# Reordering the prolog of a fused attention and two-FFN kernel

**Trace summary.** How to read it: one execution, slowest core, us unless ns; L and a number is a source line. 1 busy time by engine, 2 the same in 40 slices (tenths; PEclk the granted TensorE clock), 3 DMA queues, 4 the chain that set the end, 5 groups by cost and what they waited for, 6 DMA issues and landing times.

```text
span 855.1 us, 13219 instructions
## 1 busy us (share of the span) xinstructions
PE 837.7 (98%) x5602; PEld 792.5 (93%) x5602; DVE 415.2 (49%) x804; ACT 268.7 (31%) x425; POOL 0.7 (0%) x6
## 2 busy tenths in 40 slices
PE   6699999999999999999999999999999999999998
PEld 6699999999999999999999999999999999999997
DVE  5768546526635554624546433433444443443333
ACT  5444332214312332212334323323333333333222
POOL 0000000000000000000000000000000000000000
PEclk9999999999999999999999999999999999999999
DMA  6623031012011112211443011011011011000100
GB/s 212 204 95 132 13 100 38 14 62 74 14 62 38 38 36 77 87 38 64 127 135 107 1 38 38 0 38 38 1 38 38 1 37 38 1 1 1 38 1 37
DMA packets 21210, 45.93 MB, mean 54 GB/s; under 512 B 2208, under 2 KB 2208, under 8 KB 21152
## 3 DMA queue, kind: packets, MB, share of 16 engines
q1 hardware_dynamic: 20720, 44.31, 15.7%
q10 hardware_dynamic: 432, 0.79, 0.2%
HBM read 35.65 MB, written 9.44 MB: 53 GB/s over the span
## 4 chain that ended last, share of the span: by engine, by line
PE 93%; DVE 3%; ACT 2%; issue 1%; DMA 1%; ACTq 0%; DVEq 0%
PE y_ps L359 46%; PE h_ps L334 15%; PE h_ps L332 15%; PE h_ps L333 15%; PE att_ps L306 1%; PE att_ps L276 1%; DVE pt L586 1%; DMA w_raw<-k_blocks 1%; ACT w_hi L459 0%; DVE w_lo L618 0%; DVE w_lo L625 0%; DVE g_lo L646 0%; ACT L518 0%; ACT gate_sb L443 0%; DVE prob L565 0%
## 5 line engine op out<-in xcount | busy, mean ns | idle before, releaser
L332 PE MATMUL h_ps<-x_hi,w_hi 128*128 128x384 f32 x768 | 257.7, 336 | 2.2 <-ACT gate_sb L477 2.2
L334 PE MATMUL h_ps<-x_hi,w_lo 128*128 128x384 f32 x768 | 257.9, 336 | 0.0
L333 PE MATMUL h_ps<-x_lo,w_hi 128*128 128x384 f32 x768 | 257.2, 335 | 0.0
L633 DVE TENSOR_SCALAR gate_sb<-h_ps 128x384 f32<-128x384 f32 x96 | 53.5, 558 | 203.8 <-PE h_ps L334 203.8
L332 PEld LDWEIGHTS h_ps<-x_hi,w_hi 128*128 128x128 f32 x768 | 144.2, 188 | 6.7 <-issue 2.5
L333 PEld LDWEIGHTS h_ps<-x_lo,w_hi 128*128 128x128 f32 x768 | 144.2, 188 | 4.1
L334 PEld LDWEIGHTS h_ps<-x_hi,w_lo 128*128 128x128 f32 x768 | 144.1, 188 | 0.0
L359 PE MATMUL y_ps<-g_hi,w_hi 128*128 128x384 f32 x384 | 131.0, 341 | 4.9 <-DVE g_lo L646 4.9
L477 ACT ACTIVATE gate_sb<-h_ps 128x384 f32<-128x384 f32 x96 | 47.2, 492 | 269.0 <-PE h_ps L334 259.1
L359 PE MATMUL y_ps<-g_lo,w_hi 128*128 128x384 f32 x384 | 128.9, 336 | 0.0
L359 PE MATMUL y_ps<-g_hi,w_lo 128*128 128x384 f32 x384 | 128.8, 336 | 0.0
(11 more groups left out here) (71 smaller groups left out, 531.3 us busy)
## 6 DMA issues: line engine op xcount, KB each, us to landing
w_raw<-w_in SPq DMA_DIRECT2D x32, 256.0 KB, 2.8
w_raw<-w_out SPq DMA_DIRECT2D x32, 256.0 KB, 3.0
scratch<-y_sb SPq DMA_DIRECT2D x6, 768.0 KB, 4.1
att_in<-scratch SPq DMA_DIRECT2D x6, 768.0 KB, 4.4
att_in<-q_blocks SPq DMA_DIRECT2D x16, 256.0 KB, 3.9
att_in<-v_blocks SPq DMA_DIRECT2D x16, 256.0 KB, 2.8
att_in<-k_blocks SPq DMA_DIRECT2D x15, 256.0 KB, 4.3
out<-y_sb SPq DMA_DIRECT2D x5, 768.0 KB, 3.6
```

The source lines that it names most:

```text
L332: pe.matmul(bank, a_hi, b_hi, start=(k == 0), stop=False)
L333: pe.matmul(bank, a_hi, b_lo, start=False, stop=False)
L334: mm = pe.matmul(bank, a_lo, b_hi, start=False, stop=(k == KD - 1))
L633: dve.tensor_scalar(u_sb[:, b, :], h_ps[:, b, 0:TOK], -1.0, 1.0, ALU.max, ALU.min).then_inc(clip_made, 1)
```

**Starting point.**

| what | before |
|---|---|
| median time | 856.79 us |
| profiled execution: its time, its span | 856.87 us, 855.1 us |
| TensorE (PE) busy | 837.7 us, 98% of the span |
| VectorE (DVE), ScalarE (ACT) busy | 415.2 us, 268.7 us |
| first product of tile 0 begins | 21.66 us |
| granted TensorE clock, 0 to 21.6 us, 21.6 to 35 us, 35 to 65 us, 65 to 85 us | 0.92, 0.99, 0.95, 1.00 |
| chain that ended last: PE, DVE, ACT | 93%, 3%, 2% |

**Task.**

```python
def _attn_ref(q, k, v):                      # (4, 8, 576, 64), chunks of 64 tokens
    scores = scale * np.matmul(q_c, k_c.transpose(0, 1, 2, 4, 3))
    scores = scores - np.max(scores, axis=-1, keepdims=True)
    attn = np.exp(scores)
    attn = attn / (np.sum(attn, axis=-1, keepdims=True) + 1e-09)
    return np.matmul(attn, v_c)
def _moe_ref(x, w_in, w_out):
    h = x @ w_in
    return (h * np.tanh(softplus(h))) @ w_out          # softplus(h) = h above 20
def _moe2_ref(x, w_in, w_out):
    h = x @ w_in
    g = np.where(h >= 1, h, np.where(h <= -1, 0.0, (h + 1) ** 2 / 4))
    return g @ w_out
```

**Patch.** The order of several queues changes, and one copy moves to another engine. In the prolog the three exponentials come first on ScalarE, TensorE turns the next block's probabilities ahead of a block's values, and block 2's turned probabilities are copied by ScalarE and VectorE, a half each. The first product of chunk 0 runs pass by pass, so the pass with the low part of x comes last. Blocks 1 and 2 swap their PSUM banks. Block 3's softmax and the split of weights 3 move from the prolog into tile 0, and tile 0's sections are at chunks 4, 7 and 10. Twelve idle matmuls (`keep_busy(6)`) go. The queue of SyncE is not changed.

```diff
+FIRST_SECTIONS = (4, 7, 10)
...
-                       gate_sb[:, 2 * D:3 * D], y_ps[:, 2:4, :], 1)
+                       gate_sb[:, 2 * D:3 * D], h_ps[:, :, :], 1)
...
-                      gate_sb[:, 4 * D:5 * D], gate_sb[:, 5 * D:6 * D], h_ps[:, :, :], 2)
+                      gate_sb[:, 4 * D:5 * D], gate_sb[:, 5 * D:6 * D], y_ps[:, 2:4, :], 2)
...
@@ TensorE
+            def very_first_product():
+
+                pe.wait_ge(w_first, 1)
+                pe.wait_ge(x_hi_made, SUB)
+                pe.wait_ge(x_split, SUB - 1)
+                for n, (w, x) in enumerate(((w_hi, x_hi), (w_lo, x_hi), (w_hi, x_lo))):
+                    if n == 2:
+                        pe.wait_ge(x_split, SUB)
+                    for k in range(KD):
+                        mm = pe.matmul(h_ps[:, 0, 0:TOK], w[:, 0, P * k:P * k + P], x[:, TOK * k:TOK * k + TOK],
+                                       start=(n == 0 and k == 0), stop=(n == 2 and k == KD - 1))
+                mm.then_inc(h_done, 1)
...
-                    if layer == 0 and not last and s in SECTIONS:
-                        a = SUB * (T + 1) + SECTIONS.index(s)
+                    sections = FIRST_SECTIONS if first else SECTIONS
+                    if layer == 0 and not last and s in sections:
+                        a = SUB * (T + 1) + sections.index(s)
...
             turn_probs(0, home)
+            turn_probs(1, second)
             pe.wait_ge(v_in, 16)
             values(0, home)
-            turn_probs(1, second)
+            turn_probs(2, third)
             pe.wait_ge(v_in_1, 16)
             values(1, second)
-            turn_probs(2, third)
+            pe.wait_ge(x_split, 1)
+            home_scores(SUB)
             pe.wait_ge(v_in_2, 16)
             values(2, third)
-            pe.wait_ge(x_split, 1)
-            home_scores(SUB)
-            keep_busy(6)
-            pe.wait_ge(x_split, SUB)
-            for s in range(LEAD):
+            very_first_product()
+            for s in range(1, LEAD):
...
@@ ScalarE
+                    if layer == 0 and first and s == 0:
+                        split_weights(0, W_AHEAD - 1)
+                    if layer == 0 and first and s == 2:
+                        act.preload_act_table_set(EXP_SET)
+                        softmax_exp(SUB)
+                        act.preload_act_table_set(GATE_SET)
                     if layer == 0 and first and s + W_AHEAD < CHUNKS:
                         split_weights(0, s + W_AHEAD)
...
             softmax_exp(1, second)
+            softmax_exp(2, third)
             spread_turned(0, home)
-            softmax_exp(2, third)
+            split_weights(0, 1)
+            spread_turned(1, second)
             round_block(0, 0, 0, home)
-            spread_turned(1, second)
-            split_weights(0, 1)
+            spread_turned(2, third, parts=(0,))
             round_block(1, 0, 1, second)
-            spread_turned(2, third)
             round_block(2, 0, 2, third)
+            act.preload_act_table_set(GATE_SET)
             split_weights(0, 2)
-            softmax_exp(SUB)
-            act.preload_act_table_set(GATE_SET)
-            split_weights(0, 3)
...
@@ VectorE
+                    if layer == 0 and first and s == 1:
+                        rest_of_first_weights(W_AHEAD - 1, 0)
+                        rest_of_first_weights(W_AHEAD - 1, 1)
+                        rest_of_weights(0, W_AHEAD)
+                    if layer == 0 and first and s == 2:
+                        softmax_max(SUB)
+                    if layer == 0 and first and s == 3:
+                        softmax_norm(SUB)
+                        turn_probs(SUB, 0)
+                    if layer == 0 and first and s == 4:
+                        turn_probs(SUB, 1)
...
-                    if layer == 0 and first and s + W_AHEAD < CHUNKS:
+                    if layer == 0 and first and s > 0 and s + W_AHEAD < CHUNKS:
                         rest_of_weights(0, s + W_AHEAD)
...
             softmax_norm(1, second)
+            softmax_norm(2, third)
             rest_of_first_weights(0, 0)
-            softmax_norm(2, third)
             rest_of_block(0, 0, 0, home)
-            rest_of_first_weights(1, 0)
+            spread_turned(2, third)
             rest_of_block(1, 0, 1, second)
             rest_of_block(2, 0, 2, third)
+            rest_of_first_weights(1, 0)
+            rest_of_first_weights(0, 1)
             rest_of_first_weights(2, 0)
-            rest_of_first_weights(0, 1)
             rest_of_first_weights(1, 1)
-            softmax_max(SUB)
             rest_of_first_weights(2, 1)
-            softmax_norm(SUB)
-            rest_of_first_weights(3, 0)
-            rest_of_first_weights(3, 1)
-            turn_probs(SUB, 0)
-            turn_probs(SUB, 1)
             tile(0, 0, first=True)
```

More of the change, by code:

```diff
@@ L173, in attention_then_two_ffns @@
         pt_by_act = sem("pt_by_act")
+        pt_by_dve = sem("pt_by_dve")
         pt_made = sem("pt_made")
@@ L299, in values @@
                     pe.wait_ge(pt_by_act, a + 1)
+                    if a == 2:
+                        pe.wait_ge(pt_by_dve, 1)
                 else:
@@ L437, in softmax_exp, with spread_turned @@
                 act.activation(at.prob, at.prob, ACT.Exp, scale=SCALE).then_inc(exp_made, 1)
-            def spread_turned(a, at):
+            def spread_turned(a, at, parts=(0, 1)):
                 act.wait_ge(pt_done, a + 1)
-                for c in range(2):
+                for c in parts:
                     move = act.copy(at.pt[HD * c:HD * c + HD].rearrange("p e r q -> p (e r q)"),
@@ L501, in tile @@
                 for s in range(CHUNKS):
-                    attend = layer == 0 and not last and s - LEAD in SECTIONS
+                    sections = FIRST_SECTIONS if layer == 0 and first else SECTIONS
+                    attend = layer == 0 and not last and s - LEAD in sections
                     if layer == 0:
@@ L511, in tile @@
                     if attend:
-                        u = SECTIONS.index(s - LEAD)
+                        u = sections.index(s - LEAD)
                         a = SUB * (T + 1) + u
@@ L589, in turn_probs, with spread_turned @@
                     turn.then_inc(pt_made, 1)
+            def spread_turned(a, at):
+                dve.wait_ge(pt_done, a + 1)
+                dve.tensor_copy(at.pt[HD:P].rearrange("p e r q -> p (e r) q"),
+                                at.ps[HD:P, 1, :].rearrange("p (g q) -> p g q", q=HD)).then_inc(pt_by_dve, 1)
             def rest_of_block(a, T, u, at=home):
@@ L675, in tile @@
                         empty_y(T - 1, 0 if first else layer)
-                    if attend and s - LEAD in SECTIONS:
-                        u = SECTIONS.index(s - LEAD)
+                    if layer == 0 and first and s == 1:
[9 more added lines that the diff above has]
+                        turn_probs(SUB, 1)
+                    if attend and s - LEAD in sections:
+                        u = sections.index(s - LEAD)
                         a = SUB * (T + 1) + u
@@ L682, in tile @@
                         rest_of_block(a, T + 1, u)
-                    if attend and s - LEAD - 1 in SECTIONS:
-                        a = SUB * (T + 1) + SECTIONS.index(s - LEAD - 1) + 1
+                    if attend and s - LEAD - 1 in sections:
+                        a = SUB * (T + 1) + sections.index(s - LEAD - 1) + 1
                         if a < BLOCKS:
@@ L687, in tile @@
                             turn_probs(a, 0)
-                    if attend and s - LEAD - 2 in SECTIONS:
-                        a = SUB * (T + 1) + SECTIONS.index(s - LEAD - 2) + 1
+                    if attend and s - LEAD - 2 in sections:
+                        a = SUB * (T + 1) + sections.index(s - LEAD - 2) + 1
                         if a < BLOCKS:
```

**After the run.** New time over old: 1.0094, so slower.

The changed kernel takes 865.43 us (median of six runs, 863.48 to 866.75) against 856.92 us for the kernel before in the same runs: 8.5 us slower, ratio 1.0094 with a 95% interval of 1.0079 to 1.0110. The profiled execution took 865.0 us, its span 863.2 us (before: 856.87 and 855.1).

What follows compares the result with a forecast made beforehand. TensorE was taken to bound the kernel, stopping after its first product only for a few first-tile waits. Sum: 856.8 - 2.7 - 1.8 - 7.1 + 6 + 10.7 = 861.9 us; predicted 861.5 us, between 856 and 866.

Steps and rivals of the forecast that it cites:

- Late weights: In tile 0, SyncE issues weights 10 only after block 3's values; TensorE waits about 2.4 us, then 2.3 us.
- The shorter distance between sections: Tile 0's sections three chunks apart give too few products to cover block 4's transposes: 3.3 and 2.7 us more waiting.
- The start: In the prolog, the reordered queues let the first product begin near 19.0 us instead of 21.66, a gain of 2.7 us.
- The waits of the first four chunks: Block 3's softmax, weight groups and table loads queue there: waits of about 1.1, 1.0, 2.3 and 1.5 us, 6 in all.
- The clock: First tile: twelve matmuls slowed behind the 4.2 us wait (3.87 against 2.08 us) recover 1.8 us; further drops would add.
- The way to the other side: Weights 10 arrive before ScalarE needs them and early queues drain in time: near 853 us; faster had chance 0.16.

**Why the prediction was right, and where its terms were not.**

The kernel became slower as forecast, by 8.5 us where 4.7 us were forecast (861.5 us; the sum itself gives 861.9). The main cause is the move of tile 0's attention sections from chunks 2, 6 and 10 to 4, 7 and 10 while SyncE kept its order of loads: that move alone, made in the kernel before, took it from 857.5 to 870.1 us, and undoing it in the changed kernel took it to 854.75 us. So the sections cost about 11 us, and the rest of the change gains some 3 us (ratio to the kernel before 0.9963, 0.9951 to 0.9975).

The sum named the right mechanism, but it came near in part by luck: two terms were too hopeful and one was too dark. Up to block 5's values, against the kernel before, the start gained 0.9 us instead of 2.7, the clock lost 4.1 us instead of gaining 1.8, and the waits grew by 5.0 us (7.16 to 12.13) instead of 9.6 (7.1 to 16.7).

- Late weights: right. The forecast was that weights 10, issued behind block 4's v and so behind block 3's values, stop ScalarE and VectorE and give TensorE waits of 2.4 and 2.3 us, 4.7 in all. The load was issued at 55.67 us and landed near 60 us, ScalarE waited 9.55 us, and TensorE waited once for it, 3.67 us. With these weights issued ahead of v, at 45.05 us, the waits from there to block 5's values fell from 8.34 to 3.31 us, 5.0 us, close to the forecast. The time fell by 7.2 us, from 865.4 to 858.2, because the clock rose with it.
- The shorter distance between sections: right in mechanism, too large. Waits of 3.3 and 2.7 us for the transposes were forecast ahead of block 4's and 5's values, on top of those for the weights; the rows used, 12.5 us of products against 15 us to the end of the transposes, give 2.5. They were 3.13 and 1.54 us, and with the weights in time 2.28 and 1.03 us. From 858.2 us, with the weights early, to 854.75 us, with the sections back, it is 3.5 us.
- The start: mis-sized, and mostly by the clock. The first product was to begin at 19.0 us and began at 20.73 in the profiled execution, because TensorE ran the prolog slowly: its turns of blocks 0's and 1's probabilities took 1.97 and 1.86 us, where block 1's took 1.08 us in the profiled execution with the sections moved back. With the same order up to there it began at 19.47 to 19.98 us in the three other kernels. An execution can differ so without any change of order: with the prolog of the kernel before the first product began at 21.66 us in one execution and at 23.82 in another. It would not have counted for much: with the reordered prolog alone it began at 19.63 us and the time was that of the kernel before, 857.59 against 857.5 us.
- The waits of the first four chunks: 6 us were forecast, 3.8 us came (0.96, 0.75 and 2.08 us).
- The clock: the step that failed. The 1.8 us lost to a lower clock behind the wait of 4.2 us were to come back; lower clocks behind the new waits were named as a risk and left out of the sum. The wait of 4.2 us did go, but the clock fell behind smaller ones: the twelve matmuls behind a wait of 2.08 us took 3.20 us instead of 2.08, and the second products behind the waits of 3.67 and 3.13 us took 4.00 and 3.75 us up to the start of the next product, where 2.19 us is usual at full clock. The granted clock was 0.88 from 50 to 65 us and 0.83 from 65 to 85 us, and TensorE lost about 4 us more than in the kernel before. With the sections at 2, 6 and 10 the clock was 1.00 from 50 to 85 us, in the old order of the prolog and in the new.
- The way to the other side, weights in time and a time near 853 us, assumed the start and the clock to come through in full. With the weights in time the kernel took 858.2 us.

That block 3's softmax and weights 3 inside the tile bring the gain of some 3 us is shown by difference: with them and the sections back the kernel took 854.75 us, with them in the prolog 857.59. In the two profiled executions that gain is the clock's. Block 3's values began at 46.92 and 49.39 us, 2.5 us apart. With them in the prolog the first second product and the first product behind it took 3.98 and 2.90 us from start to start, where 2.19 and 2.08 us are usual at full clock: 2.6 us lost. The runs agree: the mean granted clock was 0.995 to 0.998 in the seven runs with them in the tile and 0.990 to 0.996 in the ten with them in the prolog. Why this order keeps the clock up stays open.

**What to carry to other kernels.**

When work moves to a later place, look up every wait of the queue that issues loads: a load that needs nothing of that work, but stands behind one that does, moves with it. The Trainium skill, page "DMA: Bandwidth & Descriptors", section "Rules for kernel authors", says to issue a DMA early and to wait for it late; the run with weights 10 issued 10.6 us earlier, and 7.2 us less time, agrees. Before work is taken out of a prolog to start the main loop sooner, find what holds the loop's second step: a first product 2.0 us earlier, alone, brought the first second product forward by 0.76 us and the time by nothing. And a sum of waits is not the whole price of a wait: about half of the 8.1 us lost here was a lower clock behind the waits.

**What the runs showed of the hardware.**

The clock did not follow the length of the last wait. Behind a wait of 2.05 us ahead of the same second product the granted clock of 35 to 50 us was 0.89 with the weights issued early and 1.00 with the sections moved back, where a wait of 3.10 us came on top. What TensorE had done from its first product on was nearly the same in both, with waits of 1.86 and 0.76 us in the first and 1.80 and 0.75 us in the second.

In a prolog a granted clock of 1.00 can mean that nothing is on record yet. The 32 matmuls of block 0's scores began at 5.06 us in both of these executions; the first is the kernel after, the second that with the sections back:

```profile
5.06 1.13 PE L278 MATMUL att_ps<-att_in 64*64 64x64 f32 x32 [0.65 <-DMA att_in<-q_blocks]
```

```profile
5.06 0.69 PE L278 MATMUL att_ps<-att_in 64*64 64x64 f32 x32 [0.65 <-DMA att_in<-q_blocks]
```

They took 1.13 and 0.69 us, yet the granted clock from 5.0 to 9.8 us is given as 1.00 in the first, the slow one, and as 0.82 in the second. The list of clock levels that the trace holds begins at 17.1 us of the span in the first and at 4.7 us in the second, and the time ahead of it counts as full clock. Behind its first entry the list and the pace agree: in the kernel after it has the low level from 41.03 to 44.44 us, and there the matmuls of 384 columns began 0.32 us apart, on either side 0.17 us. The Trainium skill, page "TensorE: Matmul & The Clock Gate", section "Seeing it yourself", warns that recorded events of the clock have been seen to be unreliable; in this case the events on record hold, and what misleads is the stretch before the first of them. There the duration of a known matmul is the better witness.
